# Another order of making the expert tile tables: tile rows ahead of expert order and weights

## The edit

DVE's instructions for the tables are put in another order and shared out among four functions.

- `tile_rows` now comes first. It copies the counts, finds each expert's number of tiles, the running ends and starts, the last tile's number in `tab_x`, and row 3 of `tab_e`; then it raises `tile_rows_known`.
- `e_x_lo(2)` comes behind it.
- `expert_order` makes the list of the experts and raises `experts_known`.
- A new function `tile_experts` makes rows 0 and 1 of `tab_e`. It waits for `experts_known` and `tile_rows_known`, and makes the comparison with `starts` again, which `tile_rows` has overwritten.
- `split_tiles` is as before but for its wait on `tile_rows_known`, which has gone.

```diff
+            def tile_rows(e):
                 for x in range(2):
                     link(nc.vector.tensor_copy(cnt2[:, x, :], g_ps[:, RK0:RK0 + E]))
                 link(nc.vector.tensor_copy(cnt, turned(cnt2, e)))
-                link(nc.vector.tensor_copy(ident_e, turned(ids, e)))
                 link(nc.vector.tensor_scalar(it_p[:], iota_r[:, 0:NT], float(P), None, ALU.mult))
...
                 link(nc.vector.tensor_reduce(tiles_e, cmp[:], AX.X, ALU.add))
+                link(nc.vector.tensor_tensor_scan(ends, ones_t[:], tiles_e, 0.0, ALU.mult, ALU.add))
+                link(nc.vector.tensor_scalar(tab_x[:, E + 1:E + 2], tl[:, 2, E - 1:E], -1.0, None, ALU.add))
+                link(nc.vector.tensor_tensor(starts, ends, tiles_e, ALU.subtract))
+                link(nc.vector.tensor_scalar(rows_e, starts, -float(P), None, ALU.mult))
+                link(nc.vector.tensor_tensor(rows_e, rows_e, turned(base, e), ALU.add))
+                link(nc.vector.tensor_tensor(lt_e[:], it, by_tile(ends), ALU.is_lt))
+                link(nc.vector.tensor_tensor(ge[:], it, by_tile(starts), ALU.is_ge))
+                link(nc.vector.tensor_tensor(lt_e[:], lt_e[:], ge[:], ALU.mult))
+                link(nc.vector.tensor_scalar(ge[:], it, float(P), None, ALU.mult))
+                link(nc.vector.tensor_tensor(ge[:], ge[:], by_tile(rows_e), ALU.add))
+                link(nc.vector.tensor_tensor(ge[:], ge[:], lt_e[:], ALU.mult))
+                link(nc.vector.tensor_reduce(tb[:], ge[:], AX.X, ALU.add))
+                nc.vector.tensor_copy(tab_e[:, 3, :], tb[:]).then_inc(tile_rows_known, 1)
+
+            def expert_order(e):
+                link(nc.vector.tensor_copy(ident_e, turned(ids, e)))
                 link(nc.vector.tensor_scalar(some, tiles_e, 1.0, None, ALU.min))
...
                 nc.vector.tensor_copy(tab_x[:, 0:E], tl[:, 11, :]).then_inc(experts_known, 1)
-            def tile_rows(e):
...
+            def tile_experts():
                 dve.wait_ge(experts_known, 1)
+                dve.wait_ge(tile_rows_known, 1)
                 link(nc.vector.tensor_tensor(ge[:], it, by_tile(starts), ALU.is_ge))
-                link(nc.vector.tensor_tensor(lt_e[:], lt_e[:], ge[:], ALU.mult))
                 link(nc.vector.tensor_tensor(ge[:], ge[:], by_tile(some), ALU.mult))
                 link(nc.vector.tensor_reduce(tb[:], ge[:], AX.X, ALU.add))
                 link(nc.vector.tensor_scalar(tab_e[:, 0, :], tb[:], -1.0, None, ALU.add))
                 link(nc.vector.tensor_scalar(tab_e[:, 1, :], tab_e[:, 0, :], 1, None, ALU.bitwise_and))
...
             e_h_lo(0)
+            tile_rows(lead_e)
+            e_x_lo(2)
             expert_order(lead_e)
-            e_x_lo(2)
-            tile_rows(lead_e)
+            tile_experts()
             split_tiles()
```

More of the change, by code:

```diff
@@ L1249, in turned @@
                 return x[:].rearrange("p a b -> p (a b)")[:, bass.ds(e, E)]
-            def expert_order(e):
+            def tile_rows(e):
                 for x in range(2):
@@ L1286, in tile_rows @@
                 link(nc.vector.tensor_scalar(tab_e[:, 1, :], tab_e[:, 0, :], 1, None, ALU.bitwise_and))
[L1287 to L1291, removed]
             def split_tiles():
@@ L1298, in split_tiles @@
                 link(nc.vector.tensor_tensor(tmp, tmp, starts, ALU.add))
-                dve.wait_ge(tile_rows_known, 1)
                 link(nc.vector.tensor_tensor(ge[:], it, by_tile(tmp), ALU.is_equal))
```

## The program it belongs to

```python
logits = x @ w_gate
expert_idx = np.argmax(logits, axis=1)
...
gate_w = probs[np.arange(N), expert_idx]
for e in range(E):
    mask = expert_idx == e
    if not mask.any():
        continue
    xe = x[mask]
    h = np.maximum(xe @ w1[e], 0.0)
    ye = h @ w2[e]
    out[mask] = gate_w[mask, None] * ye
```

## Where the time went without the edit

| | us |
|---|---|
| median of the runs shown (3) | 1038.8 |
| profiled execution | 1037.98 |
| its span | 1036.3 |
| PE busy in the span | 982.6 (95%) |
| DVE busy | 515.8 (50%) |
| ACT busy | 439.5 (42%) |
| POOL busy | 309.5 (30%) |
| mean granted clock of PE | 0.981 of full |

### Profiler output for the unedited kernel

How to read it: one execution, slowest core, us unless ns; L and a number is a source line. 1 busy time by engine, 2 the same in 40 slices (tenths; PEclk the granted TensorE clock), 3 DMA queues, 4 the chain that set the end, 5 groups by cost and what they waited for, 6 DMA issues and landing times.

```text
span 1036.3 us, 19975 instructions
## 1 busy us (share of the span) xinstructions
PE 982.6 (95%) x5694; PEld 790.3 (76%) x5695; DVE 515.8 (50%) x1227; ACT 439.5 (42%) x767; POOL 309.5 (30%) x653
## 2 busy tenths in 40 slices
PE   5779999999999999999989799999999999999994
PEld 2557777777787777888768688888888888888883
DVE  2667676765667666766746522243352524422221
ACT  3536456655565546565542412142331423312210
POOL 2754221222222222345661212222221212211210
PEclk9889999999999999999999899999999999999997
DMA  9402322221232311611015711133161511111110
GB/s 341 158 11 82 92 83 92 92 87 54 74 94 93 92 31 42 214 45 44 27 52 183 275 60 41 45 127 122 41 205 49 192 51 41 49 42 41 41 45 25
DMA packets 64760, 92.63 MB, mean 89 GB/s; under 512 B 42944, under 2 KB 45120, under 8 KB 64704
## 3 DMA queue, kind: packets, MB, share of 16 engines
q1 hardware_dynamic: 55584, 61.96, 18.7%
q0 software_dynamic: 9120, 29.97, 8.4%
HBM read 70.37 MB, written 21.54 MB: 89 GB/s over the span
## 4 chain that ended last, share of the span: by engine, by line
PE 89%; POOL 3%; DVE 2%; issue 2%; ACT 2%; DMA 1%; SPq 0%; POOLq 0%; ACTq 0%; DVEq 0%
PE ps L1447 40%; PE ps L1540 19%; PE ps L1454 9%; PE ps L1512 7%; PE ps L1521 3%; PE ps L1483 3%; PE ps L1561 2%; PE ps L1422 2%; PE ps L1440 2%; PE ps L1402 2%; POOL w_scaled L466 1%; PE ps L1411 1%; POOL w_sum L468 1%; DMA qb<-y_sorted 1%; POOL w_in L453 0%
## 5 line engine op out<-in xcount | busy, mean ns | idle before, releaser
L1540 PE MATMUL ps<-w_out,zr 128*128 128x512 f32 x864 | 226.1, 406 | 2.5 <-ACT w_out L654 2.5
L1447 PE MATMUL ps<-W,zr 128*128 (+1 forms) x912 | 221.1, 399 | 2.6 <-DVE zr L1206 2.6
L1447 PE MATMUL ps<-W,xr 128*128 (+1 forms) x912 | 219.3, 396 | 2.8 <-POOL small L604 2.8
L1447 PEld LDWEIGHTS ps<-W,zr 128*128 128x128 f32 x912 | 171.3, 191 | 37.4 <-issue 2.8
L1447 PEld LDWEIGHTS ps<-W,xr 128*128 128x128 f32 x912 | 169.5, 189 | 37.2 <-DVE xr L1201 2.8
L1540 PEld LDWEIGHTS ps<-w_out,zr 128*128 128x128 f32 x864 | 153.1, 188 | 40.3 <-issue 6.9
L480 POOL TENSOR_TENSOR small<-half 128x1 f32<-128x1 f32 x78 | 24.6, 315 | 324.0 <-DVE yb L1218 186.7
L876 ACT ACTIVATE zr<-ps 128x1024 fp32r<-128x1024 f32 x38 | 39.0, 1026 | 193.8 <-PE ps L1454 193.8
L1218 DVE TENSOR_SCALAR yb<-ps,gate 128x512 f32<-128x512 f32 x38 | 28.5, 751 | 130.8 <-PE ps L1447 130.7
L1201 DVE TENSOR_TENSOR xr<-ps,xr 128x512 fp32r<-128x512 f32 x39 | 26.9, 691 | 133.1 <-ACT xr L866 127.7
L871 ACT ACTIVATE hbuf<-ps 128x1024 f32<-128x1024 f32 x38 | 38.8, 1022 | 126.1 <-PE ps L1447 126.1
(11 more groups left out here) (224 smaller groups left out, 1417.2 us busy)
## 6 DMA issues: line engine op xcount, KB each, us to landing
raw_e<-w_exp SPq DMA_DIRECT2D x48, 512.0 KB, 5.3
qb<-y_sorted POOLq DMA_DIRECT2D x40, 257.0 KB, 3.0
vb<-v_t SPq DMA_DIRECT2D x16, 640.0 KB, 5.3
kb<-k_t SPq DMA_DIRECT2D x16, 576.0 KB, 4.3
qb<-q_t SPq DMA_DIRECT2D x144, 64.0 KB
y_sorted<-pad SPq DMA_DIRECT2D x8, 257.0 KB, 3.4
raw_in<-w_moe SPq DMA_DIRECT2D x4, 512.0 KB, 9.4
raw_out<-w_moe SPq DMA_DIRECT2D x4, 512.0 KB, 8.3
```

Of the source, the lines that this page charges most:

```text
L1447: mm = nc.tensor.matmul(dst, lhs[:, a, k * P:(k + 1) * P], rhs(b, cols), start=(first and n == 0), stop=(last and n == 2))
L1540: mm = nc.tensor.matmul(y_ps, zr[:, a, k * P:(k + 1) * P], w_out[:, b, k * D:(k + 1) * D], start=(n == 0), stop=(n == 3 * KF - 1))
```

## On the chip

Change in run time: -0.28%.

The changed kernel takes 1035.62 us in the median of 7 runs, the kernel before 1038.8 of 7: a ratio of 0.9972 (95% interval 0.996 to 0.9983). The forecast was 1035.7. Measured again later, beside other kernels, it gave 1033.52 against 1039.49, 0.9937 (0.9924 to 0.995).

The account below looks back on a forecast made before the run. TensorE, busy 95% of the span, was taken as the bound, with a 5.6 us wait for tile 3's rows. e_up(3) 4.7 sooner, clock fall +1.6: 1037.98 to 1034.9, plus 0.8 for the median: 1035.7; range 1033.0 to 1037.5.

Parts of the forecast that it names:

- row table known: On DVE, three pieces leave the way to the row table, together 5.23 us: known at 561.09 instead of 566.32.
- row load's landing takes: GpSimd's load of tile 3's rows, among the weight loads, lands in 3.3 us, at 569.0.
- fourth chunk landed: SyncE's fourth chunk of the second expert's weights lands about 574.9, just as ACT comes to it, leaving no slack.
- control work to e_up(3): TensorE's read of the last tile, loop entry and two table reads, behind the wait for e_relu(2): 3.06 us.
- fall of the clock in it: After 2.2 us idle ahead of e_up(3), TensorE's clock falls and its 24 products lose 1.6 us.
- what is late next: On TensorE: e_down(1) waits for e_h_lo(1), then control work behind e_relu(2) sets e_up(3) at 580.0 instead of 584.67.
- a row of 2.05 us and one of 2.57: Earlier TensorE waits: the first in the opening, followed by full clock; the second near the end, by 1.6 us lost.
- 0.44 against 0.28: Chances of the forecast with a clock fall in e_up(3), 1035.7, and of the rival without it, 1034.1.
- weighed as a rival: TensorE's control work is hidden while instructions queue; e_x_lo(3) sets e_up(3) at 579.0, clock stays: 1033.1, chance 0.08.
- far end: Tile 3's row load taking 6.44 us as before, landing at 572.4; TensorE was said not to stand still for it.
- last sign: The forecast is wrong if the row load still sets the start of e_down(1) by a microsecond or more.
- a fixed landing of 2.7: The last padding store, which GpSimd awaits ahead of its loop, issued at 560.9, lands at 563.6 and doesn't move.

Follow-up runs that it names:

- after: The changed kernel in the profiled execution of its first measurement, 1035.62 us; its times lie 0.93 us later than in the trace of before.
- a3: The changed kernel, with GpSimd also waiting for tables_done before its loop, so tile 3's row load is held back: 1042.63 us, ratio 1.0034.
- a2: The changed kernel, with TensorE's table reads made ahead of e_turn_h(2) and tile 3 written out ahead of the loop: ratio 0.9955.
- a1: The changed kernel, with eight unused matmuls of 512 columns put on TensorE behind e_turn_h(2), in the gap ahead of e_up(3): ratio 0.9943.
- b4: The changed kernel, with SyncE also waiting for tables_done before it loads the second expert's weights: 1042.4 us, ratio 1.003.
- c1: The changed kernel, with three of the eight padding stores issued by ACT instead of SyncE: ratio 0.9965.
- c2: b1, with SyncE also waiting for tile 3's rows to land before it loads the second expert's weights: ratio 0.9933.
- b1: The changed kernel, with tile 2's step written out on ACT and DVE: e_relu(2), e_x_hi(3), e_x_lo(3) ahead of the four weight chunks: ratio 0.9955.
- c3: b1 and c1 together, against the kernel before: 1031.69 us, ratio 0.992.
- b3: b1, with TensorE's table reads also made ahead of e_turn_h(2) as in a2: ratio 0.9947.
- changed again: The changed kernel, unaltered, measured a second time beside other kernels: 1033.52 us, ratio 0.9937.
- a4: The kernel before, with only the two weight columns of tab_e moved behind the row column; expert list still first: 1037.56 us, ratio 0.9983.
- b5: The kernel before, without the new table order, with tile 2's step written out as in b1: ratio 0.9989.

## Afterwards

### Why the prediction was right, step by step

All times of after are less 0.93.

| step | forecast | measured |
|---|---|---|
| row table known | 561.09 | 561.13 |
| row load issued | 565.7 | 565.24 |
| row load's landing takes | 3.3 | 4.1 (6.5 in another execution) |
| first weight load | 565.6 | 565.50 |
| fourth chunk landed | 574.9 | 573.8 |
| e_h_lo(1) ends | 570.97 | 570.95 |
| e_down(1) starts | 571.2 | 571.00 |
| e_relu(2) ends | 576.8 | 576.80 |
| control work to e_up(3) | 3.06 | 2.95 |
| e_up(3) starts | 580.0 | 579.82 |
| fall of the clock in it | 1.6 | 1.65 |

- The order of what is late next was right: the rows, then e_h_lo(1), then the control work behind e_relu(2). a3 shows the first, a2 the last. In distance from e_up(2) the gain was 4.85 us, forecast 4.7, and the fall gave back 1.65.
- The fall of the clock was a choice between a row of 2.05 us and one of 2.57, with doubt about the length of the gap. It came behind 1.87 us, less than the 2.05 that was not followed by one. So the length of the idle time doesn't decide it: the wait of 2.57 us, on which the forecast leaned, was followed by a fall in eleven traces and by none in three. That the fall came as forecast was thus in part luck, and the 0.44 against 0.28 for it had no firm ground. The fall was seen in one of the two profiled executions of the changed kernel; in the other it came in e_down(1), behind the wait for the rows. The Trainium skill (TensorE: Matmul & The Clock Gate, Part 4: PE-mode transpose) says of a transpose that it "doesn't count as PE-busy the same way"; transposes stood ahead of this gap, and ahead of the one of 2.57 us. But they stood ahead of that one in the three traces without a fall too (1.03 us of them in a1), and ahead of a2's gap of 0.97, so no run here shows that they bring a fall.
- The sequencer stopped at the wait in front of it: PE's read of the last tile started within 0.1 us of e_relu(2)'s end, in b4 and c1 too, where e_down(1) ended at another moment (in a1, with eight more matmuls ahead of it, 0.3 us behind). So the control work had no cover under e_down(1). That is against the rule of the Trainium skill (Advanced Engine Details and Errata, Sequencer Loop) that the prediction weighed as a rival.
- Mis-sized: the row load's landing. It was taken as 3.3 us with 6.44 as the far end, at 572.4, and the prediction says in both cases that TensorE, free at 569.69, doesn't stand still for it. At the far end that doesn't follow: it would stand still for 2.7 us, and no rival has this case. Up to 5.7 us the landing did no harm, for e_up(3) was held by the control work behind e_relu(2) (c1, a1: distance unchanged). At 6.5 the load cost 3.0 us of distance and moved the fall to e_down(1). By the prediction's own last sign, a row load that sets the start of e_down(1) by a microsecond or more, it was wrong for that execution. The padding was taken as a fixed landing of 2.7, though it took up to 4.1 in later executions (5.5 with the stores shared); the forecast has no case in which a term varies from run to run. The range, 1033.0 to 1037.5, held both medians, 1035.62 and 1033.52, but not the single executions from 1030.9 to 1039.2.
- The second measurement is 2.2 us below the forecast. In its executions the mean granted clock was 0.983 to 0.986 but for the profiled one at 0.980; in the first measurement it was 0.980 to 0.983. Falls of the clock that did not come are a likely cause. A rival is the part ahead of the change: the start of e_up(2) lies anywhere from 563.96 to 567.60 in the fourteen traces, a spread as large as the gain. As only the slowest execution was profiled, neither is shown.

### What to carry to other kernels

When a wait is taken away, look in the trace for what else came close behind it: here e_h_lo(1), e_relu(2) with four weight chunks ahead of it, and TensorE's own control work left gaps of 2.7 us in place of one of 5.6, and a new fall of the clock cost 1.6 us, where the old one had cost 2.3. Where two loads now leave within a microsecond of each other, the small one that is waited for should be made to go first, by a wait ahead of the large one, where what waits for the large one has room. In c2 this made the small load land in 2.9 us, for a later wait of 1.82; its ratio lies below b1's, with intervals that overlap. Where there is no room, holding the large load costs more than it brings (b4). Distances inside a trace show which wait comes last, but one trace is one execution: the changed kernel had 15.85 in one and 18.84 in another.

### What the runs showed of the hardware that was not expected

- A load of 257 KB landed in 2.9 to 3.0 us over 4 us ahead of the 512 KB loads of another queue (c2, b4), in 4.1 to 4.2 when it left within 0.3 us of the first of them (after, a2, c3), in 5.4 to 5.7 at 0.5 to 0.6 us behind it (a1, b1, c1), and in 6.2 to 6.7 from 1.2 us on (b3, changed again, a4, b5, before, a3).
- Issuing three of eight stores from a second engine didn't land them sooner: the last left 2.1 us earlier, and the median to landing was 5.5 us (c1) instead of 3.2 to 4.2 (changed kernel, both traces).
- A fall of TensorE's clock to 1.2 GHz came behind a gap of 1.87 us and not behind ones of 2.05, 2.08 and 2.19; behind the same wait of 2.57 us near the end it came in eleven traces of fourteen. Where the clock fell, the next 24 products took 7.26 to 8.34 us instead of 5.7, and the length of the gap doesn't order them: 8.08 behind 3.65 us, 7.34 behind 3.55, 7.26 behind 5.34, 8.22 behind 8.36.
- TensorE's read of a table entry started within 0.1 us of the end of e_relu(2), for which the transposes ahead of it in the program waited (after, b4, c1), and not with the end of the matmuls before them.
